# Transposing attention keys on VectorE instead of TensorE beside a feed-forward layer

### Which function is being tuned?

```python
f = 1.0 / (1.0 + np.exp(-f_logit))
for t in range(S):
    state = f[:, :, t, :, None] * state + np.einsum('bhd,bhe->bhde', k[:, :, t], v[:, :, t])
    y[:, :, t] = np.einsum('bhd,bhde->bhe', q[:, :, t], state)
...
x = y.transpose(0, 2, 1, 3).reshape(B * S, H * D)
r = np.maximum(x @ w_in, 0.0)
x = (r * r) @ w_out
h = x @ w_in2
out = (h * np.tanh(np.log1p(np.exp(h)))) @ w_out2
```

### What does the change do?

For jobs from 4 on, the four TensorE transposes and the ScalarE copy go. For jobs 4 to 19 VectorE turns the keys from `kt` to `ktT` in 16 instructions, each with four blocks of 32 by 32 (one per pair of heads); they stand in VectorE's order at the end of the iteration after `begin[j]`. The quarter with partitions 96 to 127 goes first, as the first quarter then overwrites 16 of its columns, and a semaphore stands between. The partitions 96 to 127 of `kt` are cleared once at the start, the last 16 of them never being written otherwise. For jobs 20 to 23 nothing is transposed. The increments read `ktT` at the new places and wait for the turned keys.

```diff
--- before.py
+++ after.py
@@ -145,7 +145,7 @@
             return 5 if j in (1, 3) else 2
 
         def k_bank(j):
-            return j % 2 if j < B else 4
+            return j % 2
 
         def y_bank(j):
             return (4, 7, 2, 5)[j] if j < B else 4
@@ -189,10 +189,10 @@
         def ps_h2(t):
             return ps[:, t % 5, :]
 
-        names = """set_up zeroed st_zeroed const_ready causal_ready
+        names = """set_up zeroed st_zeroed kt_zeroed const_ready causal_ready
             ft_exped ft_capped ft_logged sums_done m_ready
             exped inv_f scanned logged p_ready ends_kept kt_ready gp_ready qp_ready qt_ready pc_ready
-            kT_done kT_out a_done a_out y_done kv_done s_added s_ready
+            kT_done kT_out kT_over kT_turned a_done a_out y_done kv_done s_added s_ready
             mx_kept mx_out mx_in mx_reduced flag_ready
             fsel_zeroed f_set_up f_loaded f_ready fv_loaded fkv_ready fst_ready fw_ready fy_done fy_out
             fy_stored fx_in fx_hi fx_split fh_done fr_ready fwt_ready fg_hi fg_ready fg_used fo_out f2_stored
@@ -248,6 +248,11 @@
 
         def key_rows(j):
             return ktT[:, j % 2, :, :]
+
+        def key_block(j, quarter):
+
+            at = (Q * quarter + Q // 2) % R
+            return ktT[:, j % 2, :, at:at + Q]
 
         def v_rows(j):
             return gb[:, j - 2, :].rearrange("p (h c) -> p h c", c=DV) if j in (2, 3) else vb[:, j % 2, :, :]
@@ -471,7 +476,8 @@
             def decayed_keys(j):
                 pool.wait_ge(k_in[j % 2], 16 * (j // 2 + 1))
                 pool.wait_ge(s_["scanned"], j - B + 1)
-                pool.wait_ge(s_["kT_done"], j - 1)
+                pool.wait_ge(s_["kT_done"], min(j - 1, B))
+                wait(pool, s_["kT_turned"], min(j - B - 1, NJ - 2 * B))
                 pool.wait_ge(s_["a_done"], j - 1)
                 k = halves(kt[0:R, j % 2, :, :])
                 m, raw = halves(mb[0:R, j % 2, :, :]), halves(kb[0:R, j % 2, :, :])
@@ -534,9 +540,7 @@
 
             def keys_out(j):
                 act.wait_ge(s_["kT_done"], j + 1)
-                if j >= B:
-                    act.wait_ge(s_["kv_done"], min(j - 1, NJ - B))
-                elif j >= 2:
+                if j >= 2:
                     act.wait_ge(s_["kv_done"], j - 1)
                 nc.scalar.activation(key_rows(j), ps_k(j), ACT.Copy).then_inc(s_["kT_out"], 1)
 
@@ -613,8 +617,6 @@
             def iteration(k):
                 if k % NF == 2 and NF < k < NT and k != SPLIT + 2:
                     x2_out(k // NF - 1)
-                if (j := job(k, 0, 0)) is not None:
-                    keys_out(j)
                 if (j := job(k, 1, -1)) is not None:
                     x1_hi(j)
                 if 0 <= k < NT:
@@ -730,6 +732,7 @@
             nc.vector.memset(parts[0:HC, :, 2, :], 0.0).then_inc(s_["st_zeroed"], 1)
             nc.vector.memset(parts[HC:P, :, 0, :], 0.0).then_inc(s_["st_zeroed"], 1)
             nc.vector.memset(st[:], 0.0).then_inc(s_["st_zeroed"], 1)
+            nc.vector.memset(kt[3 * Q:P, :, :, :], 0.0).then_inc(s_["kt_zeroed"], 1)
 
             def first_cap(j):
                 dve.wait_ge(s_["ft_exped"], j + 1)
@@ -738,6 +741,7 @@
             def first_keys(j):
                 dve.wait_ge(k_in[j % 2], 16 * (j // 2 + 1))
                 dve.wait_ge(s_["m_ready"], j + 1)
+                dve.wait_ge(s_["kt_zeroed"], 1)
                 wait(dve, s_["kT_done"], j - 1)
                 wait(dve, s_["a_done"], j - 1)
                 nc.vector.scalar_tensor_tensor(out=kt[0:R, j % 2, :, :], in0=mb[0:R, j % 2, :, :], scalar=BOUND,
@@ -774,6 +778,21 @@
                     nc.vector.tensor_tensor(new[lo:hi, :, half, :], raw[lo:hi, :, half, :], ones, ALU.mult)
                 later = causal[:, 1:3, :].unsqueeze(1).to_broadcast([P, NP, 2, HC])
                 nc.vector.tensor_tensor(new[:, :, 1::2, :], raw[:, :, 1::2, :], later, ALU.mult).then_inc(s_["a_out"], 1)
+
+            def keys_turned(j):
+
+                if j >= NJ - B:
+                    return
+                dve.wait_ge(s_["kt_ready"], j + 1)
+                dve.wait_ge(s_["kv_done"], j - 1)
+                for quarter in (3, 0, 1, 2):
+                    for block in range(4):
+                        ins = nc.vector.transpose(key_block(j, quarter)[Q * block:Q * block + Q, :, :],
+                                                  kt[Q * quarter:Q * quarter + Q, j % 2, :, Q * block:Q * block + Q])
+                    if quarter == 3:
+                        ins.then_inc(s_["kT_over"], 1)
+                        dve.wait_ge(s_["kT_over"], j - B + 1)
+                ins.then_inc(s_["kT_turned"], 1)
 
             def queries(j):
                 dve.wait_ge(s_["p_ready"], j + 1)
@@ -881,6 +900,8 @@
                     queries_refined(j)
                 if k < NT and (u := w_tile(k)) is not None:
                     weights_lo(u)
+                if (j := job(k, 1, 0)) is not None:
+                    keys_turned(j)
                 if k == SPLIT - 6:
                     dve.wait_ge(s_["ends_kept"], NJ)
                     nc.vector.reduce_max(mx[0:R, 0:1], ends[0:R, :, :].rearrange("p j n -> p (j n)"), AX_X).then_inc(s_["mx_kept"], 1)
@@ -977,18 +998,10 @@
         def _(pe):
             def keys(j):
                 pe.wait_ge(s_["kt_ready"], j + 1)
-                if j < B:
-                    pe.wait_ge(s_["p_ready"], j + 1)
-                    wait(pe, s_["kT_out"], j - 1)
-                else:
-                    pe.wait_ge(s_["xs_split"], j - 1 if j > B + 1 else 1)
-                if j == B:
-                    pe.wait_ge(s_["r1_ready"], 2)
-                if j == B + 1:
-                    pe.wait_ge(s_["kT_out"], B + 1)
-
+                pe.wait_ge(s_["p_ready"], j + 1)
+                wait(pe, s_["kT_out"], j - 1)
                 for n in (0, 2, 1, 3):
-                    if j < B and n % 2 == 1:
+                    if n % 2 == 1:
                         for at in (0, HC):
                             ins = nc.tensor.matmul(ps_k(j)[at:at + HC, n, :], kt[0:R, j % 2, n, HC - at:C - at], ident[0:R, 0:R],
                                                    start=True, stop=True, skip_group_check=True, tile_position=(0, at))
@@ -1035,9 +1048,7 @@
                 if j < 2:
                     pe.wait_ge(s_["p_ready"], j + 3)
                 elif j >= B:
-                    pe.wait_ge(s_["kT_out"], min(j + 2, NJ))
-                if j == NJ - 1:
-                    pe.wait_ge(s_["xs_split"], j)
+                    pe.wait_ge(s_["xs_split"], j if j > B else 1)
                 if s > 0:
                     pe.wait_ge(s_["s_ready"], j - B + 1)
                     for d, i, n, at in FROM_STATE:
@@ -1056,12 +1067,14 @@
                     pe.wait_ge(s_["kT_out"], j + 1)
                     pe.wait_ge(s_["a_out"], 3 if j < 2 else 4)
                 else:
+                    pe.wait_ge(s_["kT_turned"], j - B + 1)
                     pe.wait_ge(s_["r1_ready"], begin[j + 1] + 1)
                 for n in range(NP):
                     for i in range(4):
                         lo, hi = Q * i, min(Q * i + Q, R)
+                        keys_t = key_rows(j)[:, n, lo:hi] if j < B else key_block(j, i)[:, n, 0:hi - lo]
                         v0, v1 = VALUES[i // 2]
-                        ins = nc.tensor.matmul(ps_kv(j)[lo:hi, n, :], key_rows(j)[:, n, lo:hi], v_rows(j)[:, 2 * n + i // 2, v0:v1],
+                        ins = nc.tensor.matmul(ps_kv(j)[lo:hi, n, :], keys_t, v_rows(j)[:, 2 * n + i // 2, v0:v1],
                                                start=True, stop=True, skip_group_check=True, tile_position=(0, lo))
                 ins.then_inc(s_["kv_done"], 1)
 
@@ -1159,9 +1172,6 @@
                     increments(j)
                 if (j := job(k, 0, 0)) is not None:
                     scores(j)
-                if (j := job(k, -1, 0)) is not None:
-                    keys(j)
-
 
 
             def idle_products(count, bank):
```

### What did one profiled run look like?

The page is one execution under the profiler, slowest core; times in us unless marked ns, Lnnn a source line. Parts: engine busy times, 40 slices in busy tenths (PEclk is TensorE's granted clock), DMA queues, the critical chain, the costliest instruction groups (busy, mean ns, idle before and its releaser), DMA issues.

```text
span 882.5 us, 16260 instructions
## 1 busy us (share of the span) xinstructions
PE 873.4 (99%) x6282; PEld 724.2 (82%) x6282; DVE 596.8 (68%) x1054; ACT 594.8 (67%) x1026; POOL 61.4 (7%) x71
## 2 busy tenths in 40 slices
PE   8999999999999999999999999999999999999998
PEld 7788888888888888888888888888888888888886
DVE  6978545455444444342244799999898898898886
ACT  6776564554546555544566887887887887877874
POOL 0222111111111111110000000000000000000000
PEclk9999999999999999999999999999999999999999
DMA  9654221122112111100232201101001001000101
GB/s 260 205 154 129 65 81 45 44 81 73 60 45 80 45 45 60 44 13 1 92 107 90 89 19 37 37 0 37 36 1 37 36 1 37 36 0 1 37 1 36
DMA packets 25088, 50.60 MB, mean 57 GB/s; under 512 B 2674, under 2 KB 3442, under 8 KB 25010
## 3 DMA queue, kind: packets, MB, share of 16 engines
q1 hardware_dynamic: 25010, 49.56, 17.8%
HBM read 40.11 MB, written 9.44 MB: 56 GB/s over the span
## 4 chain that ended last, share of the span: by engine, by line
PE 98%; DMA 1%; SPq 0%; issue 0%; ACT 0%; DVE 0%; ACTq 0%
PE ps L1074 45%; PE ps L1091 44%; PE ps L1048 2%; PE ps L1018 2%; PE ps L1044 2%; PE ps L996 1%; PE ps L1064 1%; DMA work<-fkq 1%; SPq L287 0%; PE ps L993 0%; PE ps L1002 0%; SPq L300 0%; DVE work L749 0%; ACT work L500 0%; ACT work L541 0%
## 5 line engine op out<-in xcount | busy, mean ns | idle before, releaser
L1074 PE MATMUL ps<-xs,w_hi 128*128 128x512 f32 x1152 | 359.1, 393 | 0.0
L1074 PEld LDWEIGHTS ps<-xs,w_hi 128*128 128x128 f32 x1152 | 213.0, 188 | 43.6 <-issue 0.2
L1091 PE MATMUL ps<-g_hi,w_lo 128*128 128x512 f32 x576 | 224.1, 389 | 0.0
L1074 PE MATMUL ps<-xs,w_lo 128*128 128x512 f32 x576 | 224.1, 389 | 0.0
L1091 PE MATMUL ps<-g_hi,w_hi 128*128 128x512 f32 x576 | 224.1, 389 | 0.0
L1091 PE MATMUL ps<-g_lo,w_hi 128*128 128x512 f32 x576 | 224.1, 389 | 0.0
L834 DVE TENSOR_TENSOR g_lo<-gb,g_hi 128x512 fp32r<-128x512 f32 x96 | 68.0, 708 | 214.4 <-ACT gb L567 214.4
L562 ACT ACTIVATE rb<-ps 128x512 f32<-128x512 f32 x96 | 57.3, 597 | 159.7 <-PE ps L1074 159.7
L1074 PEld LDWEIGHTS ps<-xs,w_lo 128*128 128x128 f32 x576 | 108.1, 188 | 22.7
L1091 PEld LDWEIGHTS ps<-g_lo,w_hi 128*128 128x128 f32 x576 | 108.1, 188 | 22.5
L1091 PEld LDWEIGHTS ps<-g_hi,w_lo 128*128 128x128 f32 x576 | 108.1, 188 | 22.4
(11 more groups left out here) (82 smaller groups left out, 747.6 us busy)
## 6 DMA issues: line engine op xcount, KB each, us to landing
work<-fkq SPq DMA_DIRECT2D x68, 224.0 KB, 3.4
stage<-w SPq DMA_DIRECT2D x24, 384.0 KB, 3.1
work<-v_tok SPq DMA_DIRECT2D x22, 256.0 KB, 3.7
x_scratch<-yo SPq DMA_DIRECT2D x6, 768.0 KB, 3.8
xs<-x_scratch SPq DMA_DIRECT2D x6, 768.0 KB, 4.8
out<-work SPq DMA_DIRECT2D x17, 256.0 KB, 2.1
yo<-w SPq DMA_DIRECT2D x8, 384.0 KB, 5.0
work<-f_tok SPq DMA_DIRECT2D x4, 224.0 KB, 3.7
```

Of the source, the lines that this page charges most:

```text
L1074: ins = nc.tensor.matmul(bank, w[:, f, k * P:(k + 1) * P], xs[:, half, part, k, :], start=k == 0 and i == 0, stop=k == KT - 1 and i == 2)
L1091: ins = nc.tensor.matmul(ps[:, 5 + d, :], w[:, f, cols], g[:, slot, :], start=f == 0 and i == 0, stop=f == NF - 1 and i == 2)
```

### How long did it take before?

| | |
|---|---|
| time, median of 3 runs | 885.56 us |
| span of the profiled execution | 882.5 us |
| TensorE busy | 873.4 us (99%) |
| VectorE busy, whole span | 596.8 us (68%) |
| VectorE busy, 40 to 110 us | 50.73 of 70 us |
| VectorE busy, 110 to 400 us | 131.72 of 290 us |
| TensorE in the same two stretches | 70.00 of 70, 290.00 of 290 us |
| granted TensorE clock | 1.00 in every stretch |
| chain that ended last | TensorE 98% |
| key transposes (L996), 40 to 400 us | 76, 10.40 us busy |

### Did it help?

New time over old: 1.0031, so close to no change.

The changed kernel takes 888.02 us (886.16 to 891.61) against 885.66 us for the kernel before in the same comparison: ratio 1.0031, 95% interval 1.002 to 1.0043. It is slower by 0.3%, 2.4 us between the medians and 2.7 us by the ratio, where 881.0 us was forecast. The profiled execution has a span of 886.3 us against 882.5 us.

A forecast was written before the change was run, and what follows sets the result against it. TensorE was taken to bound the kernel where the change acts. 885.6 - 8.2 (transposes saved) + 3.0 (early stall) + 0.6 (start and small waits) = 881.0 us, range 877.2 to 885.2.

The forecast's parts named there:

- TensorE is the bound and a job's four transposes are worth 0.41 us, 8.2 us over 20 jobs: TensorE's product stream: removing one job's transposes shortens 1.09 us to 0.68 us, saving 0.41 us, 8.2 us for 20 jobs.
- From job 8 on the new work hides on VectorE: VectorE, job 8 on: a job spans four feed-forward tiles of about 4 us, with over 10 us idle for 3.5 us.
- A transpose costs 0.29 us busy and 0.22 us from start to start, 3.5 us per job: VectorE's 16 transposes of 32x128 per job: price estimated from operations over 512 elements (0.69 us) and 4 (0.16 us).
- The early jobs cost one wait of 3 us, at the increments of job 6: Job 6's keys, turned by VectorE at 85.7 us but wanted by TensorE at 82.94: one stall near 3 us.
- Clearing the key tile costs 0.4 us at the start: Kernel start: clearing the key tile may cost 0.4 us, beside a summed 0.6 us for start and small waits.
- The strongest way to the other side: VectorE transposes at 0.5 us, 8 us per job: stalls of about 11 us over jobs 5 to 7, 888.5 us; slower: 0.09.

### Why was the prediction wrong?

The change saves what was forecast on TensorE and loses more than that on VectorE, in four jobs. **The main cause of the slower time is that turning the keys of the closely spaced jobs 4 to 7 made VectorE late and TensorE wait for it: 9.8 us lost between the scores of job 4 and those of job 8, 6.9 us of it waits and about 1.5 us a lower clock behind the longest one.** With nearly no transposes in these four jobs the kernel took 876.6 us instead of 888.0; with these four put back on TensorE and the rest left on VectorE it took 879.2 us.

- *TensorE is the bound and a job's four transposes are worth 0.41 us, 8.2 us over 20 jobs.* Right. The distance from one job's scores to the next fell from 19.79 to 19.38 us, and with 16 of the jobs changed and the early four on the old path the time fell by 6.6 us (interval 4.6 to 8.7).
- *From job 8 on the new work hides on VectorE.* Right. TensorE stayed busy for 290.00 of 290 us from 110 us on, with 69 us more of VectorE work (58 us of it transposes). One job's transposes take 5.07 us there, out of over 10 us that VectorE had idle per job.
- *A transpose costs 0.29 us busy and 0.22 us from start to start, 3.5 us per job.* This term was mis-sized and is the step that failed. The busy time was near (0.303 us), but 16 took 5.07 us, 0.317 us each: none overlapped the next. The estimate took the overlap from rows in which neighbouring instructions began on the same partitions. Here each transpose reads or writes another group of 32 partitions than the one before. With the same instructions ordered so that four in a row stayed on one group, the mean distance fell to 0.23 us (0.19 to 0.24 within a group, 0.27 to 0.29 at a change), a job to 3.6 us, and the kernel from 886.7 to 882.7 us. The Trainium skill, "VectorE: DVE Perf Modes", section "Two Vector instructions with no wait between them", gives as a model that an instruction whose input or output starts in another quadrant (group of 32 partitions) than the last input or output in that memory is held until all earlier ones have finished; the two traces agree, with a distance of 0.31 to 0.34 us between transposes of 0.30 us where each changes its group, and 0.19 to 0.24 us between transposes of 0.26 us where it does not.
- *The early jobs cost one wait of 3 us, at the increments of job 6.* The place was right, but it was not the only one. TensorE waited 3.9 us there, 2.6 us at the scores of job 6 and 0.4 us ahead of an earlier product, and after the longest wait it ran at the lower clock. The price explains most of this. With 11 of 16 transposes in these jobs, 3.50 us per job as the prediction had assumed, 4.5 us were lost instead of 9.8 and the kernel took 882.1 us, 1.1 us above the forecast. Even then the losses were not the forecast ones: 1.7 us of waiting at the scores, 0.8 us at the increments, and most of the rest at the lower clock (1.3 us on the nine products behind the scores alone). The prediction did not see that the queries of the next job stand behind the turning in VectorE's order, nor the slower clock after a wait. It had VectorE reach the turning of job 6 2.3 us later than before; in the changed kernel it came 6.3 us later (86.08 instead of 79.8 us), 1.6 us of which were there already at the scores of job 4.
- *Clearing the key tile costs 0.4 us at the start.* Not shown. Moving it to GpSimd left the time at 888.02 us, though it cleared VectorE's way at the start. In the profiled executions at full clock the last increments ahead of the first layer start at 26.45 us before and at 27.06 to 28.35 us in the changed kernel and its variants, but the times leave little room for a cost: with jobs 4 to 7 nearly unturned 885.7 - 8.2 = 877.5 us would be the time without any, and 876.6 us was measured. What the change adds at the start is open.
- *The strongest way to the other side.* It was the right mechanism: too dear a transpose with stalls at jobs 5 to 7. It asked for 0.5 us and 8 us per job, however; 0.317 us and 5.07 us were enough to lose 9.8 us, so that its 888.5 us came close to the measured 888.0 us partly by luck. The chance of 0.09 was too small, since a price that no row showed was multiplied by 16 and stood where VectorE had little idle time.

The sum by the runs: 885.7 - 8.2 + 9.8 = 887.3 us, against 888.0 measured. A second fall of the clock is a likely part of the 0.7 us that is left. The ten of the 20 executions of the changed kernel with a mean granted clock of 0.998 took 887.1 us in the median, the ten with 0.990 to 0.996 took 889.7 us; the kernel before had a mean as low in one of the 19 executions beside either group of experiments. Two variants were profiled in an execution with a mean of 0.994, and both show the clock near 0.50 between 26 and 34 us, ahead of the first layer, beside the fall at the early jobs. Why the changed kernel falls there in half of its executions is open.

### What carries over to other kernels?

Moving work off the bounding engine pays only where the engine that takes it has room before each deadline. Look at the busy share of that engine in the densest stretch, not over the span, and list what stands behind the new work in its order, since each of those results becomes late too. Where one stretch is dense, leave the old path there: it kept 6.6 us of the 8.2 us here. For many small VectorE instructions count the distance from start to start and not the busy time, and order them so that neighbours stay on the same 32 partitions.

### What did the runs show of the hardware?

- A transpose of 32x128 float32 elements on VectorE is 0.30 us long when it changes the group of 32 partitions and 0.26 us when it stays on the group of the one before. The distance from one start to the next is 0.31 to 0.34 us when every one changes the group, and 0.19 to 0.24 us when it stays. The groups of instructions of the two kernels with the same 256 transposes in two orders, first four in a row on one group of partitions, then changing each time (the last two figures are busy us in total and mean ns of one, then the idle time before):

```profile
L793 DVE STREAM_TRANSPOSE work<-work 32x128 f32<-32x128 f32 x192 | 41.5, 260 | 0.0
L793 DVE STREAM_TRANSPOSE ident<-work 32x128 f32<-32x128 f32 x64 | 19.3, 301 | 1.0
```

```profile
L793 DVE STREAM_TRANSPOSE work<-work 32x128 f32<-32x128 f32 x192 | 58.2, 303 | 3.0
L793 DVE STREAM_TRANSPOSE ident<-work 32x128 f32<-32x128 f32 x64 | 19.3, 301 | 0.6
```

- On TensorE the four 112x128 transposes of a job cost 0.41 us in a stream of products, against 5.07 us on VectorE.
- An operation on 112x4 elements (L809, with both inputs in SBUF) took 1.23 us instead of 0.16 while GpSimd's elementwise product ran, both ending at 77.3 us, and that one took 1.72 instead of 1.29 us:

```profile
75.59 1.72 POOL L489 TENSOR_TENSOR work<-work 112x512 f32<-112x512 f32 x1
```

  The Trainium skill, "SBUF — State Buffer", section "Who interferes with whom", has VectorE and GpSimd share a port pair by an exclusive lock; a small operation that waits for a long one agrees with that.
- The granted clock fell to 0.5 (1.2 GHz) after TensorE had waited 3.9 us in the changed kernel, but with 11 of the 16 transposes in each of jobs 4 to 7 after a wait of only 1.7 us, and not after the 0.8 us that followed:

```profile
74.00:75.00 1.00, 1.00 (x27) 0.85 (x20) 1.00 (x2) 0.00 (x0) 0.56 (x1) 0.96 0.82 268
75.00:76.00 1.00, 1.00 (x4) 0.81 (x3) 1.00 (x3) 0.00 (x0) 0.00 (x0) 0.50 1.11 277
76.00:78.00 2.00, 2.00 (x6) 1.54 (x6) 1.94 (x6) 0.00 (x0) 0.00 (x0) 0.50 0.85 244
```

  In the changed kernel a wait of 2.6 us at the same place left the clock at 1.00. So a wait's length alone does not say whether the clock falls. The two falls made the nine products behind them 3.4 and 3.5 us long instead of 2.2 us.
